# Row halves compared pairwise ahead of the top-32 search: larger and smaller elements searched apart, then merged

**Profiler page.** One profiled execution on the slowest core, in us unless ns is written; L12 is line 12 of the kernel. 1 busy time (PEld: TensorE's weight loads), 2 busy tenths in 40 slices (PEclk: granted clock), 3 DMA queues, 4 the chain that ended last, 5 costly groups with the idle time before them and its releaser, 6 DMA issues.

```text
span 940.3 us, 16056 instructions
## 1 busy us (share of the span) xinstructions
PE 776.7 (83%) x4434; PEld 418.5 (45%) x4435; DVE 759.8 (81%) x1668; ACT 515.7 (55%) x1074; POOL 332.7 (35%) x553
## 2 busy tenths in 40 slices
PE   3677657766699989876998998679998889999995
PEld 1344435444444444444444444444444444444442
DVE  7999999999999999999999999999999441111100
ACT  3666666656577777665777677576776401111110
POOL 1343433424343543434353534254453221010111
PEclk7666586767699999976999999879999999999998
DMA  3091101021208777842287769215779562854820
GB/s 127 17 394 38 40 14 53 1 67 37 75 10 325 290 312 293 305 167 76 96 326 306 287 233 362 107 60 194 273 298 347 227 258 90 328 222 194 328 80 24
DMA packets 23456, 171.13 MB, mean 182 GB/s; under 512 B 5259, under 2 KB 6539, under 8 KB 15184
## 3 DMA queue, kind: packets, MB, share of 16 engines
q10 hardware_dynamic: 6624, 96.47, 26.0%
q1 hardware_dynamic: 12912, 62.43, 17.8%
q0 software_dynamic: 3840, 11.28, 3.2%
HBM read 160.73 MB, written 10.75 MB: 182 GB/s over the span
## 4 chain that ended last, share of the span: by engine, by line
DVE 39%; issue 29%; PE 27%; ACT 2%; DMA 1%; POOL 1%; DVEq 0%; ACTq 0%; POOLq 0%
DVE top L1025 21%; DVE work L1033 14%; PE ps L706 8%; PE ps L711 8%; PE ps L562 2%; PE ps L553 2%; PE ps L427 2%; PE ps L456 1%; PE ps L417 1%; PE ps L696 1%; ACT p_sb L795 1%; DVE rinv L996 1%; PE ps L688 1%; POOL p_sb L1367 1%; ACT pT_sb L803 1%
## 5 line engine op out<-in xcount | busy, mean ns | idle before, releaser
L1025 DVE MAX8 top<-work 128x8 f32<-128x576 f32 x423 | 293.0, 753 | 0.9 <-DVE gates L1121 0.5
L427 PE MATMUL ps<-id_sb,p_sb 128*128 128x128 f32 x720 | 130.5, 322 | 120.1 <-ACT p_sb L795 120.1
L1367 POOL TENSOR_TENSOR p_sb<-s_sb,p_sb 128x576 f32<-128x576 f32 x143 | 202.2, 1414 | 64.9 <-ACT p_sb L788 45.6
L1033 DVE MATCH_REPLACE8 work<-top,work 128x576 f32<-128x576 f32 x282 | 207.3, 750 | 0.0
L427 PEld LDWEIGHTS ps<-id_sb,p_sb 128*128 128x128 f32 x720 | 93.9, 164 | 170.6 <-issue 169.5
L788 ACT ACTIVATE p_sb<-s_sb,edge 128x576 f32<-128x576 f32 x143 | 108.3, 770 | 78.0 <-POOL edge L1362 77.5
L1362 POOL TENSOR_SCALAR edge<-top 128x1 f32<-128x1 f32 x143 | 30.6, 214 | 332.5 <-DVE top L1025 322.5
L803 ACT ACTIVATE pT_sb<-ps 128x640 f32<-128x640 f32 x144 | 101.1, 702 | 84.8 <-PE ps L427 81.3
L417 PE MATMUL ps<-qk_sb 64*128 64x288 f32 (+1 forms) x640 | 128.6, 534 | 5.8 <-DMA qk_sb<-in_qk 4.1
L1258 DVE TENSOR_SCALAR moe<-ps 128x512 f32<-128x512 f32 x22 | 15.2, 692 | 137.9 <-PE ps L706 137.9
L456 PE MATMUL ps<-pT_sb,v_sb 128*64 128x64 f32 (+5 forms) x1152 | 112.9, 354 | 12.1 <-ACT pT_sb L803 12.1
(11 more groups left out here) (150 smaller groups left out, 680.2 us busy)
## 6 DMA issues: line engine op xcount, KB each, us to landing
w_sb<-in_w ACTq DMA_DIRECT2D x46, 2048.0 KB, 11.1
w_sb<-in_w SPq DMA_DIRECT2D x18, 2048.0 KB, 12.7
qk_sb<-in_qk SPq DMA_DIRECT2D x15, 864.0 KB, 4.9
v_sb<-in_v SPq DMA_DIRECT2D x16, 320.0 KB, 3.4
x_dram<-w_sb SPq DMA_DIRECT2D x3, 1024.0 KB, 4.8
qk_sb<-in_qk SPq DMA_DIRECT2D x2, 432.0 KB, 3.5
x_dram<-w_sb SPq DMA_DIRECT2D x1, 768.0 KB, 9.8
x_dram<-w_sb SPq DMA_DIRECT2D x6, 64.0 KB, 4.9
```

The lines of the kernel that those rows point to most:

```text
L427: mm = pe.transpose(ps[:, bank + c // 4, (c % 4) * P:(c % 4 + 1) * P], p_at(n % GROUP)[:, c * P:(c + 1) * P], id_sb[:, :])
L1025: dve.max(top[:, par, j, rnd, :], src).then_inc(chain, 1)
L1033: dve.match_replace(work[:, j, :], top[:, par, j, rnd, :], src, NEG).then_inc(chain, 1)
L1367: pool.tensor_tensor(p_at(j)[:, 0:S], s_at((GROUP * k + j) % RING), p_at(j)[:, 0:S], ALU.subtract).then_inc(added, 1)
```

**Starting point.**

| stretch of the span, us | PE busy | DVE busy | ACT busy | POOL busy | granted PE clock |
|---|---|---|---|---|---|
| 0 to 940.3 | 776.7 (83%) | 759.8 (81%) | 515.7 (55%) | 332.7 (35%) | |
| 20 to 200 | 121.48 | 180.00 | 115.74 | 72.51 | 0.69 |
| 200 to 400 | 171.38 | 199.01 | 135.97 | 83.08 | 0.89 |
| 400 to 600 | 172.19 | 198.88 | 139.90 | 86.78 | 0.91 |
| 600 to 720 | 104.20 | 119.80 | 80.08 | 52.27 | 0.93 |

**Computes.**

```python
# q, k, v: (4, 8, 576, 64) float32
scores = (q @ k.T) / sqrt(64)                  # rows of 576
kth = np.partition(scores, -32, axis=-1)[..., -32:-31]
scores = np.where(scores >= kth, scores, -1e9)
attn = softmax(scores)                         # sum + 1e-9
x = heads side by side of (attn @ v)           # (4, 576, 512)
# then: 8 experts, F = 1024; the expert of a token is the argmax of x @ w_gate, or that of the
# token before it where sigmoid(x @ w_local) >= 0.5; out = p[e] * relu(x @ w1[e]) @ w2[e]
```

**Patch.** The row of 576 is taken as two halves of 288, and VectorE writes the larger (`max`) and the smaller (`min`) of each pair into tiles of their own, one TENSOR_TENSOR of 128x864 each for a group of three. It then finds the 32 largest of the larger elements (four MAX8 and three MATCH_REPLACE8 on 288) and the 16 largest of the smaller ones (two and one). With the lists a and b in falling order, the 32nd largest of all is the maximum over i = 0..16 of min(a[31-i], b[i-1]), where b[-1] is a large constant: one TENSOR_TENSOR (`merge`, 128x51) and one TENSOR_REDUCE (`threshold`) a group. They are issued among the first MAX8 of the following group, and GpSimd now makes the three edges of a group in one operation after them. The halves of group g+1 are made inside group g (`larger_halves`), ahead of its last two sets of MAX8, and wait there for the evacuated scores of group g+1. The ends of the last group and the place of some late tiles in the memory change too.

```diff
--- before.py
+++ after.py
@@ -61,7 +61,10 @@
 FROM = 4
 CHUNKS = 4
 BIAS = 10
-CHAIN = GROUP * (2 * ROUNDS - 1)
+UPPER = ROUNDS
+LOWER = ROUNDS // 2
+TOPS = TOPK + 1 + TOPK // 2
+CHAIN = GROUP * (2 * UPPER - 1 + 2 * LOWER - 1)
 RING = 3 * GROUP
 GW = E + 1
 XW = D + GW
@@ -94,11 +97,13 @@
         qk_sb = sb("qk_sb", [P, 2, 2, S + HALF])
         v_sb = sb("v_sb", [P, 2, 2, KC, D])
         s_sb = sb("s_sb", [P, RING * S])
-        work = sb("work", [P, GROUP, S])
+        pair = sb("pair", [P, 4, GROUP, HALF])
         p_sb = sb("p_sb", [P, GROUP * SP_])
         pT_sb = sb("pT_sb", [P, KC, GROUP * P])
         oT_sb = sb("oT_sb", [P, GROUP * P])
-        top = sb("top", [P, 2, GROUP, ROUNDS, 8])
+        top = sb("top", [P, 2, GROUP, TOPS])
+        cuts = sb("cuts", [P, GROUP, TOPK // 2 + 1])
+        kth = sb("kth", [P, 2, GROUP])
         nmax = sb("nmax", [P, 2, GROUP])
         edge = sb("edge", [P, 2, GROUP])
         psum = sb("psum", [P, 2, GROUP])
...
@@ -180,6 +190,11 @@
         def p_at(slot):
             return p_sb[:, slot * SP_:(slot + 1) * SP_]
 
+        def halves_at(g):
+            at = GROUP * g % RING
+            both = s_sb[:, at * S:(at + GROUP) * S].rearrange("p (g h n) -> p g h n", g=GROUP, h=2)
+            return both[:, :, 0, :], both[:, :, 1, :]
+
 
 
         lane_row = small_sb[:, 0:P]
...
@@ -783,7 +802,7 @@
             def below(r, n):
                 k, j = divmod(n, GROUP)
                 t = 2 * TPU * r + n
-                act.wait_ge(edge_done, BIAS + t + 1)
+                act.wait_ge(edge_done, GROUPS * r + k + 1)
                 hold(act, turned, BIAS + t - GROUP + 1)
                 act.activation(p_at(j)[:, 0:S], s_at(n % RING), ACT.Relu, bias=edge[:, k % 2, j:j + 1],
                                scale=-STEEP).then_inc(masked, 1)
@@ -987,6 +1006,7 @@
             dve.memset(lgs[:, :, :], 0.0)
             dve.memset(own[:, :, :], 0.0)
             dve.memset(ones[:, :], 1.0)
+            dve.memset(top[:, :, :, TOPK:TOPK + 1], -NEG)
             dve.memset(lg_all[:, :], 0.0).then_inc(zeroed, 1)
 
             def reciprocals(g, par):
@@ -995,90 +1015,186 @@
                 dve.wait_ge(eps_done, g + 1)
                 dve.reciprocal(rinv[:, par, :], psum_eps[:, par, :]).then_inc(rinv_done, 1)
 
-            def own_steps(j, steps):
-
-
-                if j == 0:
-                    hold(dve, chain, steps - GROUP + 2)
-                elif j == GROUP - 1:
-                    hold(dve, chain, steps - GROUP + 1)
+            def half_at(g, j, low, rnd):
+                return pair[:, 2 + g % 2 if low else min(rnd, 1), j, :]
+
+            def best(g, j, low, rnd):
+                at = low * (TOPK + 1) + 8 * rnd
+                dve.max(top[:, g % 2, j, at:at + 8], half_at(g, j, low, rnd)).then_inc(chain, 1)
+
+            def strike(g, j, low, rnd):
+                at = low * (TOPK + 1) + 8 * rnd
+                dve.match_replace(half_at(g, j, low, rnd + 1), top[:, g % 2, j, at:at + 8], half_at(g, j, low, rnd),
+                                  NEG).then_inc(chain, 1)
+
+            def behind(g, n):
+
+                hold(dve, chain, CHAIN * g + n)
+
+            def larger_halves(g):
+
+                a, b = halves_at(g)
+                hold(dve, evac, BIAS + GROUP * (g + 1))
+                dve.tensor_tensor(pair[:, 0, :, :], a, b, ALU.max).then_inc(upper_done, GROUP)
+                smaller_halves(g)
+
+            def smaller_halves(g):
+
+                a, b = halves_at(g)
+                dve.tensor_tensor(pair[:, 2 + g % 2, :, :], a, b, ALU.min).then_inc(lower_done, 1)
+
+            def merge(g, j0=0, j1=GROUP, done=0):
+
+                a = top[:, g % 2, j0:j1, TOPK // 2 - 1:TOPK]
+                step, n = a.ap[-1]
+                a = bass.AP(a.tensor, a.offset + step * (n - 1), [*a.ap[:-1], [-step, n]])
+                hold(dve, chain, CHAIN * g + (done or CHAIN))
+                dve.tensor_tensor(cuts[:, j0:j1, :], a, top[:, g % 2, j0:j1, TOPK:TOPS], ALU.min).then_inc(cuts_done, 1)
+
+            def threshold(g, j0=0, j1=GROUP):
+
+                hold(dve, cuts_done, g + 1 + j0 // (GROUP - 1))
+                if g > 1:
+                    hold(dve, edge_done, g - 1)
+                dve.tensor_reduce(kth[:, g % 2, j0:j1], cuts[:, j0:j1, :], AX.X, ALU.max).then_inc(kth_done, 1)
+
+            def first_best(g):
+
+                if g > 1:
+                    hold(dve, nmax_done, g - 1)
+                for j in range(GROUP):
+                    hold(dve, upper_done, GROUP * g + (j + 1 if g == 0 else GROUP))
+                    best(g, j, 0, 0)
+                    if g > 0 and j == 0:
+                        merge(g - 1)
+                    if g > 0 and j == 1:
+                        threshold(g - 1)
 
             def largest(r, first):
 
                 for k in range(GROUPS):
-                    if isinstance(r, int) and GROUPS * r + k == TILES // GROUP - 1:
+                    g = GROUPS * r + k
+                    if g == TILES // GROUP - 1:
                         break
-                    base = CHAIN * (GROUPS * r + k)
-                    t0 = 2 * TPU * r + GROUP * k
-                    par = k % 2
-                    n = 0
-                    hold(dve, edge_done, BIAS + t0 - GROUP)
-                    for rnd in range(ROUNDS):
-                        for j in range(GROUP):
-                            src = s_at((GROUP * k + j) % RING) if rnd == 0 else work[:, j, :]
-                            if rnd > 0:
-                                own_steps(j, base + n)
-                            elif first and k == 0:
-                                dve.wait_ge(evac, BIAS + j + 1)
-                            elif j == 0:
-                                hold(dve, evac, BIAS + t0 + GROUP)
-                            dve.max(top[:, par, j, rnd, :], src).then_inc(chain, 1)
-                            n += 1
-                        if rnd == 1 and (k > 1 or not first):
-                            reciprocals(GROUPS * r + k - 2, par)
-                        if rnd < ROUNDS - 1:
-                            for j in range(GROUP):
-                                src = s_at((GROUP * k + j) % RING) if rnd == 0 else work[:, j, :]
-                                own_steps(j, base + n)
-                                dve.match_replace(work[:, j, :], top[:, par, j, rnd, :], src, NEG).then_inc(chain, 1)
-                                n += 1
+
+                    def routes(rnd):
+                        if rnd == 1 and g > 1:
+                            reciprocals(g - 2, k % 2)
                         if routed(r) is not None:
                             early_routes(routed(r), k, rnd)
 
+                    if g == 0:
+                        a, b = halves_at(0)
+                        for j in range(GROUP):
+                            dve.wait_ge(evac, BIAS + j + 1)
+                            dve.tensor_tensor(pair[:, 0, j, :], a[:, j, :], b[:, j, :], ALU.max).then_inc(upper_done, 1)
+                    first_best(g)
+                    if g == 0:
+                        smaller_halves(0)
+                    behind(g, 2)
+                    strike(g, 0, 0, 0)
+                    strike(g, 1, 0, 0)
+                    behind(g, 3)
+                    strike(g, 2, 0, 0)
+                    behind(g, 5)
+                    best(g, 0, 0, 1)
+                    best(g, 1, 0, 1)
+                    behind(g, 6)
+                    best(g, 2, 0, 1)
+                    routes(0)
+                    behind(g, 8)
+                    strike(g, 0, 0, 1)
+                    strike(g, 1, 0, 1)
+                    behind(g, 9)
+                    strike(g, 2, 0, 1)
+                    hold(dve, lower_done, g + 1)
+                    for j in range(GROUP):
+                        best(g, j, 1, 0)
+                    routes(1)
+                    behind(g, 12)
+                    for j in range(GROUP):
+                        best(g, j, 0, 2)
+                    behind(g, 15)
+                    for j in range(GROUP):
+                        strike(g, j, 1, 0)
+                    routes(2)
+                    behind(g, 18)
+                    for j in range(GROUP):
+                        strike(g, j, 0, 2)
+                    larger_halves(g + 1)
+                    behind(g, 21)
+                    for j in range(GROUP):
+                        best(g, j, 1, 1)
+                    behind(g, 24)
+                    for j in range(GROUP):
+                        best(g, j, 0, 3)
+                    routes(3)
+
             def last_group():
 
                 g = TILES // GROUP - 1
-                base, par, late = CHAIN * g, g % 2, GROUP - 1
-                count = [0]
-
-                def source(j, rnd):
-                    return s_at((TILES - GROUP + j) % (2 * TPU) % RING) if rnd == 0 else work[:, j, :]
-
-                def best(j, rnd):
```

(126 more changed lines are left out.)

**Estimate beforehand.** VectorE was taken to bound the attention stage, busy 518 of 520 us. From 945 us, 0.58 us less a group saves 28 us over 48 groups, losses take back about 13 us: 930 us, range 914 to 950.

**Effect.** Change in run time: +1.3%.

The kernel takes 957.17 us (median of four runs, 955.63 to 958.33) beside 945.32 us before: ratio 1.0134, 95% interval 1.0115 to 1.0153. It is slower by 1.3%. The profiled execution has a span of 953.8 us, 13.5 us more than that of before.

The account below looks back on a forecast made before the run.

Parts of the forecast that it names:

- The saving: VectorE's search: 21 operations replaced by 30 shorter ones, a group 13.95 us instead of 14.53, 28 us over 48 groups.
- the loss from late scores and a late threshold: Groups with expert work: late scores, late threshold and waits for GpSimd lose 0.35 us in each of 36, about 13 us.
- the strongest way to the other side: Wait for scores becomes a loop, threshold to mask to evacuation to halves: 1.2 us in 36 groups, 960 us; slower 0.24.
- 72 us of TensorE idle time: Attention stage, 200 to 720 us: TensorE, its clock and expert slots unchanged, has 72 us idle to give.
- The collision with GpSimd: VectorE's new two-source operations can wait for GpSimd's; counted within the losses of 0.35 us a group.

**Why the prediction was wrong.**

It said 930 us, range 914 to 950, faster; the kernel took 957.17 us.

**The saving was sized rightly.** The prediction expected shorter but more numerous operations to bring a group from 14.53 us to 13.95. Undisturbed groups take 13.86 us, so 0.66 us less where 0.58 was forecast. Over the 46 full-speed steps between the first group and the last this would be 30 us.

**The step that failed is the loss from late scores and a late threshold, put at 0.35 us in each of 36 groups, 13 us.** The last group starts 14 us later, so the losses are about 45 us: 24.2 us in 18 waits for the next group's scores, 15.6 us in the nine groups with routing, 1.6 us in the first group, and some 3 us in small pieces. The mechanism of the first was named in the prediction (the halves are asked for about 9.6 us into a group, the third evacuation of the scores ends at about 10 us), as was the late threshold; both were priced as a small correction. As the strongest way to the other side it gave 960 us, by 1.2 us in each of 36 groups. The time came near that in part by chance: the waits came in 18 groups at 1.3 us, and the routing groups, which no term had, made most of the rest.

**The main cause is the order, not the operations.** With VectorE's old search kept to the instruction, and only the threshold passed on later and the next scores asked for 4.1 us before the end of a group, the kernel took 974.7 us where before took 943.3 us: 31.4 us for the order alone, more than the whole loss of the change. Its threshold came 0.3 to 0.7 us later than that of the change (GpSimd's edge 1.9 us into the next group beside 1.6, ScalarE's third masking at 6.9 us beside 6.2), so 31.4 us is probably somewhat more than the order of the change itself costs. The change stands at 955.9 us beside these (943.3 us times its ratio of 1.0134), 18.8 us below; that is the gain of the new search together with this small difference in order. On the old search the late threshold alone cost 16.2 us and the early question alone 8.9 us; about 6 us, give or take 4 by the intervals of the runs, come only with both.

**Why the order costs: it takes up slack that TensorE's uneven work needs.** The prediction counted 72 us of TensorE idle time between 200 and 720 us as time to give. Most of them do not lie where they are needed. These are the busy times by stretch, of the 21st to 26th group of before and of the 21st to 26th group of after (columns: PE, PEld, DVE, ACT, POOL busy us and instructions, granted clock, DMA share, GB/s):

```profile
305.30:392.40 87.10, 82.29 (x551) 41.26 (x548) 87.10 (x187) 63.02 (x134) 39.19 (x64) 1.00 0.75 295
```

```profile
301.20:391.30 90.10, 84.86 (x565) 42.56 (x564) 83.75 (x284) 64.64 (x136) 36.64 (x52) 1.00 0.76 297
```

In both, TensorE is 94% busy at a granted clock of 1.00, the 2.4 GHz level; in the routing groups after them it is busy 36.28 of 51.9 us before (granted clock 0.74). With the expert matmuls in its fixed order it needs 15.2 to 15.8 us for most of these groups: in four kernels (the one after, the same with the halves made at the end of a group, the old search with both orderings, and the old search with the early question alone) the 25th group took 15.17 or 15.18 us and the 26th 15.74 or 15.75, with the old search as with the new. VectorE could still keep 14.53 us in each of them before, since TensorE was allowed to fall behind and caught up in the routing groups. In the trace of before the third evacuations, too, ended 15.17, 15.48, 12.63, 15.63, 15.17 and 15.75 us after the one before, from the 21st group to the 26th, while VectorE's groups were 14.53 us apart. So they drift later in the group: the third evacuation of the scores ended 5.6 us into the 16th group, 11.2 us into the 26th and 12.6 us into the 38th, the latest of all, and VectorE asked for it only at 14.5. These are the start of the 26th and of the 38th group on VectorE and the third evacuation in them on ScalarE, kernel before:

```profile
377.92 2.07 DVE L1025 MAX8 top<-s_sb 128x8 f32<-128x576 f32 x3
...
560.43 2.08 DVE L1025 MAX8 top<-s_sb 128x8 f32<-128x576 f32 x3
```

```profile
388.48 0.64 ACT L780 ACTIVATE s_sb<-ps 128x576 f32<-128x576 f32 x1
...
572.36 0.64 ACT L780 ACTIVATE s_sb<-ps 128x576 f32<-128x576 f32 x1
```

In the kernel after VectorE asks at 9.9 us, while everything between threshold and evacuation starts some 2 us later. The drift is cut off there, and VectorE waits. With the halves made at the end of the group the kernel took 947.3 us, 8.6 us less than the change, and still had 18.1 us of such waits, where its 21st to 26th group took 15.0 to 15.75 us: TensorE did not follow at 13.86 us there either. That part of the 0.66 us is out of reach in every order that keeps TensorE's is likely from this, but no run shows it.

**Why the routing groups got longer.** The late threshold delays ScalarE's and GpSimd's work for the previous group, and the routing on VectorE now meets it. The timeline of the kernel after, VectorE:

```profile
208.43 1.32 DVE L1216 TENSOR_TENSOR lgs<-lg_all 64x9 f32<-64x9 f32 x1
...
226.29 0.15 DVE L1249 TENSOR_TENSOR own<-small_sb,ps 64x8 bf16<-64x8 f32 x1
228.87 0.20 DVE L1234 TENSOR_REDUCE lsum<-lexp 128x5 f32<-128x40 f32 x1 [2.43 <-ACT lexp L887]
229.10 1.22 DVE L1235 TENSOR_SCALAR lsum<-lsum 128x5 f32<-128x5 f32 x1
```

GpSimd and ScalarE in the same stretches:

```profile
206.96 2.77 POOL L1480 TENSOR_TENSOR p_sb<-s_sb,p_sb 128x576 f32<-128x576 f32 x2
...
223.82 0.23 POOL L1475 TENSOR_SCALAR edge<-kth 128x3 f32<-128x3 f32 x1 [11.05 <-DVE kth L1059]
...
228.89 1.40 POOL L1480 TENSOR_TENSOR p_sb<-s_sb,p_sb 128x576 f32<-128x576 f32 x1 [0.98 <-ACT p_sb L807]
```

```profile
228.62 0.22 ACT L887 ACTIVATE lexp<-ldiff 128x40 f32<-128x40 f32 x1
```

The edge comes at 223.82; ScalarE's order puts the exponential of the logits behind three maskings, an exponential and two evacuations, at 228.62; VectorE, ready at 226.44, waits 2.43 us for it. Then a TENSOR_SCALAR on five elements takes 1.22 us and ends at 230.32, just as GpSimd's operation ends at 230.29. A TENSOR_TENSOR on nine elements does the same at 208.43: it ends at 209.75, GpSimd's two operations of 206.96 at 209.73. The waits for the exponential make 7.3 us, and the stretched small operations about 8 us: lines 1215, 1216, 1225 and 1235 are busy 14.2 us over all batches, where before the same four took 4.2 us, while the comparison of line 1219 is 2.0 us less. That is 15.3 of the 15.6 us. With the late threshold put alone into the kernel before, a wait of 2.6 us and the same 1.22 us TENSOR_SCALAR were there, and the nine routing groups took 165.1 us instead of 153.4. Moving the four operations that weigh the experts one round later took this wait away and gave nothing (959.0 us beside 955.9): TensorE's ranks, 6.7 us in three waits, were as late, and the TENSOR_SCALAR still took 1.22 us.

**The collision with GpSimd was seen, and put in the wrong place.** The prediction expected the new two-source operations to wait for GpSimd. The 47 max operations on 864 elements took 1,042 to 1,059 ns each, none longer: GpSimd was always through by then. It was the small operations of the routing that were hit. The Trainium skill's page "SBUF — State Buffer", section "Who interferes with whom", states that a VectorE instruction with two SBUF inputs contends with a GpSimd instruction that reads SBUF, and that the one that comes second blocks until the first is through; the endings at 209.75 and 209.73 agree with it. The same section names `tensor_scalar` as a kind that can enter a mode with both ports on one source and so contend with GpSimd; the endings at 230.32 and 230.29 agree with that.

What stays open: what exactly the order of the change costs, since the old search had the threshold 0.3 to 0.7 us later; and whether the delays of the routing groups would come back in the time, since no run took them away. With the threshold made at the end of its own group the kernel took 970.2 us, about 20 us less than its longer groups (0.72 us each) would give by themselves; how much of that is due to the earlier edge, and how much to the longer groups, which shorten the waits, stays open too.

**What to carry to other kernels.**

When an operation is moved to an earlier point of a loop, measure how long what it waits for may be late there, over all groups and not at their mean: here the third evacuation ended between 5.3 and 12.6 us into a group, and a question at 9.9 us cut that drift off. Idle time of the other engine helps where its work is dense, or where the order lets it fall behind there and catch up later; the 72 us of the whole stage did not spare VectorE waits of up to 1.8 us in the six groups in which TensorE was 94% busy. A change of order can be priced by itself, with the old work left in place: here that gave 31.4 us, and showed that the new search had a gain to give, of up to about 19 us.

**What the runs showed of the hardware.**

- Halving the elements of MAX8 and MATCH_REPLACE8 from 576 to 288 took the time from 750 to 443 to 446 ns: 1.06 ns an element, and some 140 ns that do not shrink. Back to back they start 0.36 and 0.43 us apart.
- A merge of 51 elements and a reduction of 51 elements cost about 0.11 us each of VectorE's time between MAX8 that do not need them. Where each waits for the one before, a group gets 0.72 us longer.
- A VectorE TENSOR_SCALAR with one tensor source, on 128x5 float32, took 1.22 us beside GpSimd's TENSOR_TENSOR, where it takes 0.17 us otherwise.
